# Adding the attention mask on VectorE instead of on TensorE

**Trace summary.** The page is one execution under the profiler, slowest core; times in us unless marked ns, Lnnn a source line. Parts: engine busy times, 40 slices in busy tenths (PEclk is TensorE's granted clock), DMA queues, the critical chain, the costliest instruction groups (busy, mean ns, idle before and its releaser), DMA issues.

```text
span 503.9 us, 9327 instructions
## 1 busy us (share of the span) xinstructions
PE 480.2 (95%) x3776; PEld 434.6 (86%) x3776; DVE 270.6 (54%) x481; ACT 250.8 (50%) x657; POOL 87.4 (17%) x152
## 2 busy tenths in 40 slices
PE   4699599999999999999999999999999999999997
PEld 3589489888888888888899989989998999989997
DVE  2569975598548956497349644834054503550030
ACT  3679854686439835586058474335213621261212
POOL 2482133041312232142012110000000100010000
PEclk9689989999999999999999999999999999999999
DMA  8941144002330312001500600001000010002002
GB/s 326 392 123 61 43 132 184 1 1 65 126 105 1 105 43 85 1 0 46 186 2 1 202 0 1 0 1 63 32 2 2 27 68 1 0 1 95 1 0 96
DMA packets 13439, 33.03 MB, mean 66 GB/s; under 512 B 1362, under 2 KB 1362, under 8 KB 13396
## 3 DMA queue, kind: packets, MB, share of 16 engines
q1 hardware_dynamic: 13396, 32.43, 18.6%
HBM read 27.71 MB, written 4.72 MB: 64 GB/s over the span
## 4 chain that ended last, share of the span: by engine, by line
PE 83%; ACT 6%; DVE 5%; DMA 2%; issue 1%; POOL 1%; SPq 1%; POOLq 0%; ACTq 0%; DVEq 0%
PE dense L430 44%; PE pt_ps L430 9%; PE score L430 8%; PE pt_ps L641 6%; PE score L641 6%; PE dense L501 4%; PE pt_ps L479 4%; PE score L465 2%; DMA qk<-qk_steps 2%; ACT vp L693 1%; DVE wr L928 1%; POOL ident L1275 1%; PE score L452 1%; DVE negmax L894 1%; DVE qk L1080 1%
## 5 line engine op out<-in xcount | busy, mean ns | idle before, releaser
L430 PE MATMUL dense<-xr,wr 128*128 128x512 f32 (+2 forms) x480 | 101.2, 371 | 0.7 <-DVE xr L913 0.7
L430 PE MATMUL dense<-ar,wr 128*128 128x512 f32 (+2 forms) x456 | 99.6, 374 | 1.3 <-DVE wr L928 1.3
L430 PEld LDWEIGHTS dense<-xr,wr 128*128 128x128 f32 x480 | 87.8, 188 | 13.3 <-DVE xr L913 0.9
L430 PEld LDWEIGHTS dense<-ar,wr 128*128 128x128 f32 x456 | 82.3, 188 | 12.8 <-DVE wr L928 1.9
L951 DVE SCALAR_TENSOR_TENSOR tmp<-tmp,taps 128x512 f32<-128x512 f32 (+2 forms) x80 | 57.0, 713 | 23.8 <-ACT tmp L743 22.3
L1202 POOL TENSOR_TENSOR vp<-vp,recip 128x1024 f32<-128x1024 f32 x17 | 32.6, 1917 | 102.4 <-DVE recip L907 102.4
L693 ACT ACTIVATE vp<-score,bias 128x128 f32<-128x128 f32 x128 | 45.0, 382 | 10.4 <-DVE bias L898 9.1
L430 PE MATMUL dense<-wr,xr 128*128 128x512 f32 x216 | 49.7, 390 | 0.0
L430 PEld LDWEIGHTS dense<-wr,xr 128*128 128x128 f32 x216 | 40.4, 188 | 8.2
L735 ACT ACTIVATE tmp<-dense 128x512 f32<-128x512 f32 (+2 forms) x40 | 22.0, 549 | 33.1 <-PE dense L430 33.1
L1275 POOL TENSOR_TENSOR ident<-ident,minus_half 128x1 f32<-128x1 f32 x18 | 9.9, 548 | 151.6 <-DVE ident L1070 151.6
(11 more groups left out here) (105 smaller groups left out, 705.3 us busy)
## 6 DMA issues: line engine op xcount, KB each, us to landing
vp<-v_rows SPq DMA_DIRECT2D x32, 256.0 KB, 3.7
qk<-qk_steps SPq DMA_DIRECT2D x10, 768.0 KB, 4.5
out_t<-vp SPq DMA_DIRECT2D x16, 288.0 KB, 2.1
x2keep<-w_in SPq DMA_DIRECT2D x2, 1024.0 KB, 9.1
qk<-w_in SPq DMA_DIRECT2D x1, 2048.0 KB, 8.0
qk<-qk_steps SPq DMA_DIRECT2D x3, 512.0 KB, 5.0
x2keep<-w_out SPq DMA_DIRECT2D x1, 1280.0 KB, 13.3
vp<-w_spatial_t SPq DMA_DIRECT2D x1, 1152.0 KB
```

Of the source, the lines that this page charges most:

```text
L430: last = mm(dst, stationary(a, t), moving(c, t), start=(t == 0 and n == 0), stop=(t == of - 1 and n == 2))
```

**Old kernel.**

| | before |
|---|---|
| median of 3 runs | 502.85 us |
| span of the profiled execution | 503.9 us |
| TensorE matmuls busy | 480.2 us (95%) |
| VectorE busy | 270.6 us (54%) |
| ScalarE busy | 250.8 us (50%) |
| GpSimd busy | 87.4 us (17%) |
| chain that ended last | TensorE 83%, ScalarE 6%, VectorE 5% |
| L894, the maximum over a score tile | 16 x 1222 ns on VectorE |

**Reference program.**

```python
def _attn_ref(q, k, v):
    window = 64
    scale = 1.0 / np.sqrt(D)
    scores = scale * np.matmul(q, k.transpose(0, 1, 3, 2))
    rel = pos[:, None] - pos[None, :]
    mask = (rel >= 0) & (rel < window)
    scores = np.where(mask, scores, -1000000000.0)
    scores = scores - np.max(scores, axis=-1, keepdims=True)
    attn = np.exp(scores)
    attn = attn / (np.sum(attn, axis=-1, keepdims=True) + 1e-09)
    return np.matmul(attn, v)
...
x = relu(x @ w_in); conv of 3 taps along the rows; x = (h * sigmoid(conv)) @ w_out
...
u, v = halves of relu(x @ w_in2); v normalised, multiplied by w_spatial, plus bias; out = (u * v_s) @ w_out2
```

**Change tried.** For doubles 5 to 17 TensorE makes no mask product, and the first q·k product of each part of the score tile starts the accumulation. VectorE, once the scores are there, adds the mask to them in place in PSUM, in one instruction over 128 x 1024 (two over 128 x 512 where one of the two windows is a sequence's first), waits for its own write, and then takes the maximum as before. Doubles 0 to 4 are as before.

```diff
+        MATMUL_MASKS = RAMP + 2
...
-                for c in range(2):
+                for c in range(2 if n < MATMUL_MASKS else 0):
                     for h in range(2):
                         rows = slice(h * HD, (h + 1) * HD)
...
-                                          k_sb[rows, max(0, j - 1):max(0, j - 1) + 2, 2 * c + i, :], start=False, stop=True,
+                                          k_sb[rows, max(0, j - 1):max(0, j - 1) + 2, 2 * c + i, :],
+                                          start=n >= MATMUL_MASKS, stop=True,
                                           skip_group_check=True)
...
             def softmax_maximum(n):

                 dve.wait_ge(score_done, n + 1)
+                if n >= MATMUL_MASKS:
+                    starts = [0 if (2 * n + u) % NB else WINDOW for u in range(2)]
+                    parts = [(slice(0, 4), starts[0])]
+                    if starts[0] != starts[1]:
+                        parts = [(slice(2 * u, 2 * u + 2), starts[u]) for u in range(2)]
+                    for tiles, at in parts:
+                        s = score.rearrange("p h (i n) -> p h i n", i=4)[:, :, tiles, :]
+                        m = mask[:, at:at + P].unsqueeze(1).unsqueeze(1).to_broadcast(
+                            [P, 2, tiles.stop - tiles.start, P])
+                        last = vec.tensor_tensor(s, s, m, ALU.add)
+                    last.then_inc(masked_done, 1)
+
+                    dve.wait_ge(masked_done, n - MATMUL_MASKS + 1)
                 vec.tensor_reduce(out=negmax[:, n % RING, :].rearrange("p (h i) -> p h i", h=2),
                                   in_=score_view(n).rearrange("p h (i n) -> p h i n", i=4), op=ALU.max, axis=AX.X,
                                   negate=True).then_inc(negmax_done, 1)
```

More of the change, by code:

```diff
@@ L199, in program @@
         score_done = sem("score_done")
+        masked_done = sem("masked_done")
         negmax_done = sem("negmax_done")
```

**Forecast.** TensorE was taken to bound the stretch, except in the first cycle, where the chain passes through VectorE. Terms: -2.6 + 2.5 + 2 x 0.8 = +1.5, with small waits about +2 us: 504.8 us, range 502.0 to 508.0 us.

**After the run.** Change in run time: +0.74%.

| | before | after |
|---|---|---|
| median of 19 runs | 503.95 us (501.2 to 507.13) | 506.99 us (504.04 to 510.34) |
| ratio | | 1.0074, 95% interval 1.0054 to 1.0094 |
| span of the profiled execution | 503.9 us | 504.9 us |
| chain that ended last | TensorE 83%, VectorE 5%, ScalarE 6% | TensorE 63%, VectorE 17%, ScalarE 13% |

A forecast was written before the change was run, and what follows sets the result against it.

The forecast's parts named there:

- The first cycle: Doubles 5 and 6: no slack, next scores already wait for exponentials, so both added VectorE passes land on the chain, +2.5 us.
- What TensorE saves: 13 groups of mask products removed, each worth 0.24 us where TensorE does not wait, some 11 x 0.24 = 2.6 us.
- The second and third cycle: Third double's wait of about 0.8 us, once a cycle, takes nearly all of the 1.0 us that four mask groups give.
- small waits at the neighbouring hand-overs: Small waits at hand-overs beside those counted, taking the sum from +1.5 us to about +2 us.
- The third double's pass: Before its transposes: 0.77 us of slack, a 1.28 us pass, transposes 0.24 us nearer; TensorE waits about 0.8 us a cycle.
- The strongest way to a slower kernel: First cycle: longer waits around double 6, lower TensorE clock for longer, +4 us more, 509 us; slower by over 1%: 0.13.

**Why the prediction was right.**

The forecast was a kernel slower by some 2 us, 504.8 us from a base of 502.85, because the waits for a longer softmax would eat what TensorE saves. The changed kernel took 506.99 us where the kernel before took 503.95 in the same comparison, ratio 1.0074 (1.0054 to 1.0094). So the way and the mechanism were right, and the loss was 3.0 to 3.7 us where 2 had been forecast; a base 1.1 us low adds to the distance, and it was the width of the range (502.0 to 508.0 us) that held the result. The main cause of the loss: a 1.23 us pass over the score tile now stands on VectorE between each double's scores and its exponentials. Where the softmax already had no slack, TensorE waits for it. The passes alone, with TensorE's mask products kept, cost 2.5 us in the first cycle and 0.9 us in each of the next two. With only doubles 5, 6 and 9 given back to TensorE the kernel took 504.08 us, as fast as the kernel before within 0.3%.

- **The first cycle, forecast +2.5 us.** Right. There VectorE is behind with splitting w_out and with the convolution, and the next scores already wait for the exponentials before them. The wait before double 6's scores grew from 3.86 to 5.13 us, and the stretch from double 6's to double 7's scores from 9.44 to 10.71 us, 1.27 each time. Net of the products saved the stage grew by 2.11 us.
- **What TensorE saves, forecast 0.24 us for a group of mask products.** Mis-sized by a little: with no mask at all the four groups of a cycle brought 0.77 us, 0.19 each, and 11 groups so 2.1 us and not 2.6. The time from a group's start to the next product's start had been read as its cost, but the q·k products behind take 0.06 us longer when they come first (1.10 for 1.04 us).
- **The second and third cycle, forecast 0.8 us of waits against 1.0 us of savings.** This step was the weak one: by the time of the cycles, 1.4 to 1.5 us of waits against 0.8 us, so +0.66 and +0.74 us where -0.2 was forecast. The term that was mis-sized is the one for small waits at the neighbouring hand-overs, put at 0.5 us in all; they cost 0.70 and 0.78 us in the two cycles (58.04 and 58.12 us as changed, 57.34 each with VectorE's queue reordered), 1.5 in all. The forecast gave the first two doubles of a cycle the slack that each has by itself and let only the third wait. But VectorE works in order. The first double's pass puts off its exponentials and reciprocals and an instruction queued behind them, the low part of the gated tile (a subtraction over 128x512 for the w_out products, 2.42 us long there), and so the second double's pass starts 1 us late although its scores are there. The second double's exponentials then hold TensorE for 0.63 to 0.73 us. Two runs show it: with the first double's mask back on TensorE that wait was gone (57.30 us a cycle for 58.04), and with all passes kept and, in these cycles, only the low part queued behind the second double's maximum it was gone too (57.34 us). In its new place the low part took 0.68 us, away from a GpSimd multiply that it had met before; whether its place or its length in that place did more, no run separates. The same reorder without the passes changed no cycle (57.38).
- **The third double's pass, forecast to make TensorE wait about 0.8 us a cycle.** Right: giving that one mask back to TensorE in the reordered queue took a cycle from 57.34 to 56.80 us, and with the 0.19 us of the mask group that is a wait of 0.73 us.
- **The strongest way to a slower kernel, a longer stretch at TensorE's lower clock.** It happens, but is not what made the loss. TensorE's granted clock falls behind the first cycle's wait in both kernels, to 0.63 over 62.3 to 66.9 us before the change and to 0.50 over 61.0 to 65.8 us after it. But in the changed kernel double 6's scores were there by 63.0 us, while VectorE, with no gap, came to their pass only at 65.90 us, so TensorE's clock was not on the path. In a kernel of this study it was 0.50, so 1.2 GHz throughout, over the 4.8 us behind the wait, and 32 q·k products took 1.95 us instead of 1.04. Filling the wait with unread products kept the clock at 1.00, 2.4 GHz, but shortened the stage by only 0.5 us, since TensorE then met the softmax chain again. The Trainium skill says of this gate (TensorE: Matmul & The Clock Gate, Part 1) that it follows how busy the engine has been of late; the trace agrees: in that same kernel TensorE had 0.44 us of work in the 4.2 us ahead of the stretch.

The three readings together (2.11 + 0.66 + 0.74 us) give 3.5 us, beside 3.0 to 3.7 timed. The forecast's own sum with the measured terms comes to about the same: -2.1 for the mask groups, +2.5 for the first cycle, +1.5 for the third doubles, +1.5 for the neighbouring waits, together +3.4 us.

The idea itself is sound for part of the doubles. With the pass on VectorE for seven doubles that have room, and TensorE's products for the others, the kernel took 502.56 us, ratio 0.9972 (0.9944 to 0.9999) to the kernel before. The interval only just excludes no gain; the two cycles, 57.01 and 56.76 us for 57.38, show where it lies.

**What to carry to other kernels.**

Work moved from a full engine to one that is half idle is free only where it fits into the slack of the chain it joins; go through the chain one instance at a time, and move it for those that have the room. Slack read at one wait can't be spent at each of several in a row: VectorE works its queue in order, so a delay that costs nothing for the first is handed to the next, by whatever is queued between them. When such a carrier is found, queue it behind the urgent work; here that gave back 0.7 to 0.8 us a cycle, and nothing at all before the passes had taken up the slack ahead of it. Look also at how long the carrier is where it stands: this one was more than three times its usual length beside another engine's work.

**What the runs showed of the hardware.**

- VectorE's subtraction over 128x512 with two inputs in SBUF took 2.42 us when it started with GpSimd's 1.90 us multiply, in the kernel before as well (2.41), and 0.68 us once it was moved away from it. The mask pass, with one input in PSUM and one in SBUF, took its usual 1.23 us in the middle of such a multiply (pass at 137.99 us, multiply from 137.20 to 139.10 us). The Trainium skill says that GpSimd shares its SBUF interfaces with VectorE and contends with instructions that have two SBUF inputs (GPSIMD Engine Reference, Specifications); the trace agrees.
- A VectorE addition in place in PSUM over 128x1024, with a bf16 mask broadcast over the 8 heads as the other input, takes 1.225 us, as long as the maximum over the same tile (1.224 us).
- The stretch ahead of the first cycle varies from run to run by more than the change is worth: the mean granted clock over 20 to 33 us was 0.65 in one profiled execution and 1.00 in another, and VectorE's first work on double 5 began at 56.4 and at 53.9 us. Two single runs of these kernels can't be compared in total, while their second and third cycles repeat to 0.1 us (57.38 us four times in the two kernels with all masks on TensorE). The first stage repeats less well, by the clock behind its wait: 53.83 and 54.35 us in those two.
